# Turning x by VectorE's 32x32 blocks from tile 3 on, in place of tile 5

**Profile.** One profiled execution on the slowest core, in us unless ns is written; L12 is line 12 of the kernel. 1 busy time (PEld: TensorE's weight loads), 2 busy tenths in 40 slices (PEclk: granted clock), 3 DMA queues, 4 the chain that ended last, 5 costly groups with the idle time before them and its releaser, 6 DMA issues.

```text
span 1254.2 us, 31964 instructions
## 1 busy us (share of the span) xinstructions
PE 1244.8 (99%) x13201; PEld 1191.8 (95%) x13201; DVE 1009.5 (80%) x1501; ACT 624.7 (50%) x1264; POOL 47.3 (4%) x79
## 2 busy tenths in 40 slices
PE   8999999999999999999999999999999999999998
PEld 7998999999999999999999999999999999999998
DVE  7999988888888887888787787877887878888643
ACT  5555554545545555444564445544444454455543
POOL 2000000000000000000000000000000000000000
PEclk9999999999999999999999999999999999999999
DMA  9112223423443323433233434234433234341230
GB/s 292 47 45 62 80 59 93 117 78 100 109 108 90 107 83 105 111 96 104 78 101 108 109 89 113 78 102 114 108 90 98 83 106 108 91 119 42 75 76 14
DMA packets 71301, 118.73 MB, mean 95 GB/s; under 512 B 7613, under 2 KB 51006, under 8 KB 71034
## 3 DMA queue, kind: packets, MB, share of 16 engines
q1 hardware_dynamic: 70412, 114.92, 33.7%
q10 hardware_dynamic: 750, 1.81, 0.5%
HBM read 80.53 MB, written 33.82 MB: 91 GB/s over the span
## 4 chain that ended last, share of the span: by engine, by line
PE 93%; DVE 4%; issue 1%; ACT 1%; POOL 0%; DMA 0%; DVEq 0%; ACTq 0%
PE up_ps L985 59%; PE out_ps L1027 22%; PE out_ps L1031 10%; DVE h L834 1%; DVE prod L263 1%; PE out_ps L907 1%; DVE y L265 1%; DVE h_lo L865 1%; ACT xn L477 0%; DMA taps<-in_weight_gen 0%; DVE w_lo L702 0%; ACT xn L504 0%; ACT h_hi L593 0%; DVE wo L709 0%; DVE xn L687 0%
## 5 line engine op out<-in xcount | busy, mean ns | idle before, releaser
L985 PE MATMUL up_ps<-xT,w_hi 64*128 64x512 f32 x4608 | 784.5, 389 | 0.7 <-DVE h L834 0.5
L985 PEld LDWEIGHTS up_ps<-xT,w_hi 64*128 64x128 f32 x4608 | 495.3, 184 | 30.1 <-issue 1.8
L985 PE MATMUL up_ps<-xT,w_lo 64*128 64x512 f32 x2304 | 481.9, 388 | 0.0
L1027 PE MATMUL out_ps<-wo,h_hi 64*128 64x384 f32 x3072 | 452.4, 353 | 0.2 <-DVE h_lo L865 0.2
L593 ACT ACTIVATE h_hi<-h 128x512 fp32r<-128x512 f32 x380 | 240.4, 633 | 402.1 <-DVE h L834 402.1
L1031 PE MATMUL out_ps<-wo,h_lo 64*128 64x192 f32 x3072 | 425.0, 247 | 0.0
L834 DVE TENSOR_TENSOR h<-up_ps,silu 128x512 f32<-128x512 f32 x384 | 263.9, 687 | 184.1 <-ACT silu L574 182.3
L1031 PEld LDWEIGHTS out_ps<-wo,h_lo 64*128 64x128 f32 x3072 | 334.5, 187 | 2.4
L1027 PEld LDWEIGHTS out_ps<-wo,h_hi 64*128 64x128 f32 x3072 | 329.4, 184 | 3.5 <-issue 0.5
L574 ACT ACTIVATE silu<-up_ps 128x512 f32<-128x512 f32 x384 | 226.9, 591 | 176.3 <-PE up_ps L985 172.6
L865 DVE TENSOR_TENSOR h_lo<-h,h_hi 128x512 fp32r<-128x512 f32 x384 | 262.2, 683 | 23.1 <-ACT h_hi L593 22.3
(11 more groups left out here) (94 smaller groups left out, 271.9 us busy)
## 6 DMA issues: line engine op xcount, KB each, us to landing
xT<-x_turned SPq DMA_DIRECT2D x162, 256.0 KB, 5.0
x_buf<-in_x SPq DMA_DIRECT2D x30, 960.0 KB, 4.8
x_turned<-raw SPq DMA_DIRECT2D x216, 96.0 KB, 2.0
result<-last SPq DMA_DIRECT2D x31, 384.0 KB, 2.4
taps<-in_weight_gen SPq DMA_DIRECT2D x1, 3136.0 KB, 15.9
xT<-xT SPq DMA_DIRECT2D x9, 256.0 KB, 3.8
raw<-in_moe_w_val ACTq DMA_DIRECT2D x6, 192.0 KB, 8.7
raw<-in_moe_w_gate SPq DMA_DIRECT2D x6, 192.0 KB, 8.4
```

Source lines behind the costliest of these rows:

```text
L985: mm = nc.tensor.matmul(ps[:, banks, :], w[rows, s, cols], xT[rows, t, s, part, :], start=(at == 0), stop=ends)
L1027: nc.tensor.matmul(out_ps[:, j, 0:2 * D], h_hi[rows, g % HB, cols], wo[rows, g, :, :].rearrange("p a d -> p (a d)"), start=(g == 0 and k < ...
```

**Timings so far.**

- time, median of 3 runs: 1255.88 us (1254.93 to 1256.29)
- the profiled execution's own time: 1256.02 us
- its span: 1254.2 us
- TensorE matmul (PE) busy: 1244.8 us (99%)
- VectorE (DVE) busy: 1009.5 us (80%)
- ScalarE (ACT) busy: 624.7 us (50%)
- chain that ended last: PE 93%, DVE 4%, issue 1%, ACT 1%
- granted clock, mean; from 20 to 25 us: 0.999; 0.69
- ScalarE's high part of the blocks (L518): 848 ns each, 27 times
- waits of PE from 76 to 200 us: 0.5 us, for h of VectorE (L834)

**Reference program.**

```python
w = exp(weight_gen - max(weight_gen)); w = w / (sum(w) + 1e-9)          # per token, head: 7 taps
y[b, s, h, g] = sum_k w[b, s, h, k] * x_pad[b, s + k, h, g]              # 8 heads of 24
x  = y.reshape(16384, 192)
xn = x / sqrt(mean(x * x, -1) + 1e-6) * rms_g
g, val = xn @ w_gate, xn @ w_val                                        # 192 -> 1536
out = (g * sigmoid(g) * val) @ w_out                                    # 1536 -> 192
```

**Change tried.** Tiles 3 and 4 are now turned by VectorE's blocks as well; TensorE's turns, the copies out of PSUM and the transfers of halves are left for tiles 1 and 2. For tile 3 the turn comes in block 7 of tile 2 (the low part in block 8), for tile 4 in blocks 6 and 7 of tile 3; later tiles keep blocks 3 and 5. One step of tile 4's convolution is moved from each of blocks 7 and 8 to block 9 of tile 2, where there was none.

```diff
-    BLOCKS_FROM = 5
+    BLOCKS_FROM = 3
...
         def turn_after(T):
-            return {0: 11, 1: 9, 2: 9, 3: 7}.get(T, FB)
+            return {0: 11, 1: 9}.get(T, FB)
+
+        def blocks_at(T):
+
+            return {3: (7, 8), 4: (6, 7)}.get(T, (3, 5))
...
-                    if f == 3 and by_blocks(T + 1):
+                    if by_blocks(T + 1) and f == blocks_at(T + 1)[0]:
                         parts_high(T + 1)
...
-                           2: ((3, 2), (3, 2), (3, 1), (3, 2), (3, 2), (3, 1, 4, 3), (4, 2), (4, 2), (4, 2), None, (4, 2), (4, 2)),
+                           2: ((3, 2), (3, 2), (3, 1), (3, 2), (3, 2), (3, 1, 4, 3), (4, 2), (4, 1), (4, 1), (4, 2), (4, 2), (4, 2)),
...
                     if not last and by_blocks(T + 1):
-                        if f == 3:
+                        if f == blocks_at(T + 1)[0]:
                             turn_blocks(T + 1)
-                        if f == 5:
+                        if f == blocks_at(T + 1)[1]:
                             parts_low(T + 1)
```

**Outcome.** The kernel now needs 0.92% more time.

The kernel got slower: 1266.39 us, median of five runs (1264.79 to 1270.0), beside 1255.0 us of the kernel before on the same chip (1254.93 to 1256.29). The ratio is 1.0092, with a 95% interval of 1.0081 to 1.0104: 11.4 us more. The profiled execution took 1266.37 us.

A forecast was written before the change was run, and what follows sets the result against it. The prediction took TensorE to bound the kernel, busy 99% of the span. Its terms, -1.0 (turns and waits) + 5.5 (tile 3) + 0.5 (tile 4) + 0.6, gave +5.6 us, so 1261.5 us, range 1256.5 to 1264.5.

The forecast's parts named there:

- a new deadline: Start of block-turned tiles 3 and 4: first hidden product waits for all six placing transfers; tile 3 idles about 5.5 us.
- VectorE's low part of tile 3: After block turn, ScalarE's high part, silu, h and a mix step, the low part ends near 132.9.
- The saving of 1.0 us: On TensorE: two dropped turns of x give back 0.7 us, the waits beside them another 0.3 us.
- From low part to placed: Path to xT, taken from earlier rows: 11.5 us, the last transfer landing 4.6 to 5.0 us after issue.
- the wait before tile 3: TensorE at tile 3: x ready near 144.4, arrival about 138.8, so about 5.5 us idle.
- Tile 4's wait: TensorE at tile 4, turned at block 6: the same count misses its start by some 0.5 us.
- The clock: After tile 3's longer pause: a lowered granted clock would cost some 1.5 us, part included; 0.6 in the sum.
- The rival way: Low part earlier and transfers landing before TensorE arrives: only the turns count, 1255.0 us; chances 0.16 same, 0.04 faster.

**Why the direction was right and the size was not.**

The main cause of the measured 11.4 us: the x of tiles 3 and 4 reaches xT too late. TensorE, which sets the end, stood idle 7.16 us before tile 3 and 2.72 us before tile 4 for the placing transfers (the six that bring the turned x from DRAM into xT), and ran tile 3's first two blocks at half clock, 2.0 us more. With the same turns, transfers and bytes made sooner, on the x of the tile before, the kernel took 1256.26 us beside 1255.18 of the kernel before: 10.3 of the 11.4 us went with the lateness.

What was foreseen. The prediction said that TensorE bounds the kernel, that two turns of 0.34 us come off it, and that a new deadline comes in front of tiles 3 and 4, which the transfers miss. Each of these is what the trace shows. The forecast of VectorE's low part of tile 3, from which the transfers follow, also held: it was put at 132.9, and ended at 131.85 in an execution that was 0.9 us ahead by then. The saving of 1.0 us by the turns and a wait was not measured by itself; TensorE reached tile 3 0.5 us earlier than before, beyond the 0.9 us lead, where 0.7 was forecast.

What failed was three terms of the sum, all too small, so that 5.6 us were forecast: the landing of the transfers, by which both waits came out too short, and the price of the clock.

1. From low part to placed. The prediction took 11.5 us, from tile 5 of the kernel before: 6.7 us until the last placing transfer is issued, and 4.6 to 5.0 us for it to land. Measured were 13.4 us for tile 3 and 13.7 us for tile 4. The issue was near (6.9 us for tile 3, 7.3 for tile 4). The landing was wrong: it was the median of six transfers, while the start of the tile waits for the last of them, which took 6.4 us in both tiles. The kernel before had shown 5.8 us for the slowest of its six, which would have added 1.0 us to the forecast; a median is the wrong statistic for a wait on all. The rest, 0.9 us for tile 3 and 1.2 for tile 4, is a landing 0.6 us slower than that and a later issue; why the landing was slower stays open. By this term the wait before tile 3 grew from 5.5 to 7.2 us. The Trainium skill's page "DMA: Bandwidth & Descriptors" says, in "Rules for kernel authors", that transfers to two separate halves of the partitions serialize, as they share the same 16 DMA engines. The trace agrees as far as it goes: while the six were under way, from 138 to 142 us, those engines were full (share 0.96 to 1.04), and the landings spread from 3.7 to 6.4 us; no run here placed x in fewer transfers.
2. Tile 4's wait. The prediction had it miss its start by 0.5 us. The path was too short by 2.2 us, and the wait was 2.72 us. The rest of that count held: from the low part (174.71) to TensorE's arrival (185.66) there were 10.95 us for a path put at 11.5. Once a deadline is missed, every further microsecond of the path is paid in full.
3. The clock. The prediction put 1.5 us on a slow start after the pause, from a stretch early in the kernel before whose clock read 0.69, and counted 0.6 of it without a reason. Measured were 2.03 us after tile 3's pause, at a clock of 0.50, and 0.1 after tile 4's, at 1.00. With 46 transposes that nothing reads put into the pause, tile 3's first two blocks took 4.23 us in place of 6.15, and the kernel 1263.95 us beside 1255.95 of the kernel before. The page "TensorE: Matmul & The Clock Gate" of the Trainium skill says, in "Loop structure matters more than you think", that TensorE goes cold in a long wait for DMA and the product behind it runs cold. The granted clock of 0.50 behind the 7.16 us agrees; behind tile 4's 2.72 us it read 1.00.

The terms as measured, -1.0 + 7.2 + 2.7 + 2.1, give 11.0 us beside the 11.4 of the medians.

The rival way, that the low part comes earlier or that the transfers land before TensorE arrives, did not happen: landing was slower than in the kernel before. Nor did the turns themselves show a cost when they came early: in the traced execution of the kernel that made them sooner, a wait of 1.2 us for the placing and the saved 1.0 us account for the whole difference from the kernel before, once 0.9 us is allowed for that the traced execution of the kernel before lost early, at a clock of 0.69. That kernel's median was still 1.1 us above the kernel before, and a cost of up to a microsecond in its other executions is not excluded. With the blocks from tile 4 on alone the kernel took 1260.92 us beside 1255.95: one late tile cost 5.0 us, a wait of 3.42 us and the lower clock behind it. The two losses of the change are therefore not fixed amounts for each tile; each moves by microseconds with the landing of one transfer and with whether the clock falls.

**What to carry to other kernels.**

Before work is moved from the bounding engine to a longer path beside it, work out when the result is ready and when it is wanted, and count the last transfer, not the median one: 0.7 us of TensorE work were saved here, and TensorE waited 9.9 us. A late operand on the bounding engine costs its wait and, where the clock falls, slow products behind it. A path of several microseconds through transfers fits where the tile before has room for it, as in blocks 3 and 5 of the later tiles, none of which waited for it, and not in the tiles whose x is finished late.

**What the runs showed of the hardware.**

The granted clock did not follow the length of the pause alone. Behind pauses of TensorE of 7.16 and 3.42 us it read 0.50, behind 2.72 us 1.00, but behind 1.90 us 0.50, behind 1.76 us 0.50 as well (from 160 to 163 us), and behind 1.18 us 1.00, each after a stretch in which TensorE had been busy throughout. Early in the kernel TensorE has a wait that ends just before 20 us: after 1.66 us of it in one run the clock read 0.70 from 20 to 25 us, and after 1.67 us in another 1.00. What else decides was not tried.

The issue of a transfer on the SyncE queue is not a small thing on such a path: at tile 3 of the change four sends at about 0.45 us and five placing transfers at 0.5 to 0.6 us fill 4.7 of the 6.9 us from the low part to the last issue, and one send ahead of them took 1.88 us.
